# Moving the preparation of the last stage's first x two expert tiles earlier in a fused attention, expert and dense kernel

## What was changed

The scaling, transposes and sums of the first group's x go behind the VectorE work of tiles 38 (half 0) and 39 (half 1), the low parts behind tile 40. The four scalings go from GpSimd to VectorE. The gates are fetched one tile earlier. ScalarE rounds the first x before it loads weight block 1, and rounds block 1 before it loads blocks 2 to 4.

```diff
@@ -403,6 +403,12 @@
             if past(u, 3):
                 return yp[j]
             return (*yp_first, *yp, yp_first[0])[2 * u + j]
+        def with_gate(u, j):
+            n = 4 * (u // 2) + u % 2 + 2 * j
+            return (y_tile(u, j).rearrange("p (c a i) -> p c a i", c=KD, a=4),
+                    gate4[:, :, 2 * n:2 * n + 1].rearrange("p (o a) i -> p o a i", o=1).to_broadcast([P, KD, 4, 32]))
 
         def turned_before(u, j):
 
@@ -546,11 +552,11 @@
                     load_y(1, 0)
                     sp.wait_ge(aux_in, 16 * NROWT)
                     sp.dma_start(gate_rows_d, aux_c.rearrange("p n c -> p (n c)")).then_inc(gate_moved, 16)
-                elif t == NT - 4:
                     sp.wait_ge(gate_moved, 16)
                     for b in range(4):
                         sp.dma_start(gate4[32 * b:32 * b + 32],
                                      gate_rows_d.rearrange("(a j) n -> j a n", a=4)).then_inc(gate_moved, 16)
+                elif t == NT - 4:
                     for n in range(2):
                         sp.wait_ge(fm_dma[n], 2 * FORMS)
                     load_y(1, 1)
@@ -1391,22 +1397,20 @@
                 act.wait_ge(fm_dma[n], FORMS)
             forms_in(act, 0, 0)
             hi_w(0, 0)
+            for q in range(2):
+                for part in range(2):
+                    hi_x(0, q, 0, part)
             last_tile = act.value_load(table[0:1, T_CUM + E - 2:T_CUM + E - 1], min_val=1, max_val=NT)
             act.wait_ge(up_done, last_tile)
             forms_in(act, 0, 1)
+            hi_w(0, 1)
             act.wait_ge(down_done, last_tile + 1)
             act.wait_ge(aux_in, 16 * NROWT)
             for i in range(2, 5):
                 forms_in(act, 0, i)
-            hi_w(0, 1)
-            hi_w(0, 2)
-            hi_x(0, 0, 0, 0)
-            hi_x(0, 0, 0, 1)
-            hi_w(0, 3)
-            hi_w(0, 4)
+            for i in range(2, 5):
+                hi_w(0, i)
             act.activation(act_warm, act_warm, ACT.Sigmoid)
-            hi_x(0, 1, 0, 0)
-            hi_x(0, 1, 0, 1)
             for i in EARLY:
                 hi_w(0, i)
             group(0, 0)
@@ -1797,7 +1801,7 @@
             tile(3, 0)
             tile(4, 1)
             gates_out()
-            with dve.Fori(2, NT // 2 - 1) as r:
+            with dve.Fori(2, NT // 2 - 3) as r:
                 for par in range(2):
                     tile(2 * r + 1 + par, par)
 
@@ -1813,10 +1817,18 @@
                 dve.tensor_tensor(hT[:, 1, at].rearrange("p c k -> p (c k)"), src, hi.bitcast(F32),
                                   ALU.subtract).then_inc(hT_lo, 1)
 
+            def scale_y(q, j):
+                dve.wait_ge(gate_moved, 16 * 5)
+                dve.wait_ge(yp_in[j], 64 * (q + 1))
+                y, by = with_gate(q, j)
+                done(pstep, dve.tensor_tensor(y, y, by, ALU.mult), 4 + 2 * q + j)
             def turn_y(g, q, par, j):
 
                 u = 2 * g + q
-                dve.wait_ge(scaled, 2 * u + j + 1)
+                if past(g, 1):
+                    dve.wait_ge(scaled, 2 * u + j - 3)
                 if j == 0:
                     if q == 0 and past(g, 2):
                         dve.wait_ge(p3_done, NPR * (g - 1))
@@ -1992,24 +2004,20 @@
                 dve.wait_ge(p3_done, m)
                 dve.tensor_tensor(halves(o_sb[2 * par + 1]), halves(bank[q]), cb[:, 0:2, :], ALU.add).then_inc(o_kept, 1)
 
-            for j in range(2):
-                turn_y(0, 0, 0, j)
-            for half in range(2):
-                sub_x(0, 0, 0, half)
-            turn_y(0, 1, 0, 0)
-            relu_h(NT - 2)
-            turn_x(NT - 1, 0)
-            split_x(NT - 1)
-            keep_y(NT - 3)
-            split_h(NT - 2)
-            turn_y(0, 1, 0, 1)
-            for half in range(2):
-                sub_x(0, 1, 0, half)
-            for part in range(2):
-                lo_x(0, 0, 0, part)
+            for t in range(NT - 6, NT - 1):
+                tile(t, 1 - t % 2)
+                if t in (NT - 5, NT - 4):
+                    q = t - NT + 5
+                    for j in range(2):
+                        scale_y(q, j)
+                        turn_y(0, q, 0, j)
+                    for half in range(2):
+                        sub_x(0, q, 0, half)
+                elif t == NT - 3:
+                    for q in range(2):
+                        for part in range(2):
+                            lo_x(0, q, 0, part)
             relu_h(NT - 1)
-            for part in range(2):
-                lo_x(0, 1, 0, part)
             keep_y(NT - 2)
             for half in range(2):
                 split_last(half)
@@ -2225,11 +2233,9 @@
 
             def scale(u, j):
 
-                n = 4 * (u // 2) + u % 2 + 2 * j
                 pool.wait_ge(yp_in[j], 64 * (u + 1))
-                x = y_tile(u, j).rearrange("p (c a i) -> p c a i", c=KD, a=4)
-                by = gate4[:, :, 2 * n:2 * n + 1].rearrange("p (o a) i -> p o a i", o=1).to_broadcast([P, KD, 4, 32])
-                pool.tensor_tensor(x, x, by, ALU.mult).then_inc(scaled, 1)
+                y, by = with_gate(u, j)
+                pool.tensor_tensor(y, y, by, ALU.mult).then_inc(scaled, 1)
 
             def scatter_out(n, par):
 
@@ -2241,15 +2247,11 @@
 
             lo_w(0, 0)
             pool.wait_ge(gate_moved, 16 * 5)
-            for u in range(2):
-                for j in range(2):
-                    scale(u, j)
             lo_w(0, 1)
             scale(2, 0)
-            lo_w(0, 2)
-            lo_w(0, 3)
             scale(2, 1)
-            lo_w(0, 4)
+            for i in range(2, 5):
+                lo_w(0, i)
             lo_w(0, 5)
             scale(3, 0)
             gate_01(0)
```

## The program it belongs to

```python
def _moe_ref(x, expert_emb, tau, w1, w2):
    ...
    for e in range(E):                                  # E = 8
        mask = expert_idx == e
        h = np.maximum(x[mask] @ w1[e], 0.0)            # 512 -> 1024
        out[mask] = gate_w[mask, None] * (h @ w2[e])    # 1024 -> 512

def _moe2_ref(x, w_in, w_out):
    h = x @ w_in                                        # 512 -> 2048
    g = h * (1.0 / (1.0 + np.exp(-h)))
    return g @ w_out                                    # 2048 -> 512
```

## The kernel as it stood

| | |
|---|---|
| median of 3 runs | 1424.74 us (1424.73 to 1424.96) |
| the profiled execution | 1423.25 us, its span 1421.3 us |
| PE busy, whole span | 1377.9 us, 97% |
| DVE / ACT / POOL busy, whole span | 982.9 / 462.0 / 665.2 us |
| PE busy in 632 to 656 us | 24.00 of 24 us, granted clock 1.00 |
| PE busy in 656 to 672 us | 10.92 of 16 us, granted clock 0.89 |
| PE busy in 672 to 720 us | 48.00 of 48 us, granted clock 1.00 |
| POOL busy in 644 to 656 us | 11.53 of 12 us |

### One profiled run, no edit

One profiled execution on the slowest core, in us unless ns is written; L12 is line 12 of the kernel. 1 busy time (PEld: TensorE's weight loads), 2 busy tenths in 40 slices (PEclk: granted clock), 3 DMA queues, 4 the chain that ended last, 5 costly groups with the idle time before them and its releaser, 6 DMA issues. The chain is left out here.

```text
span 1421.3 us, 27711 instructions
## 1 busy us (share of the span) xinstructions
PE 1377.9 (97%) x9507; PEld 1243.4 (87%) x9508; DVE 982.9 (69%) x1413; ACT 462.0 (33%) x681; POOL 665.2 (47%) x522
## 2 busy tenths in 40 slices
PE   7999999999999999998999999999989999999996
PEld 4666778778888888887999999999989999999996
DVE  5888555545555555557987877777898777877773
ACT  4887400330001021103433433434453333333331
POOL 1466707797802871418677777776341101110111
PEclk9999999999999999999999999999999999999998
DMA  9994765886624763544554555454763333333330
GB/s 345 374 355 145 263 159 123 250 264 155 211 71 110 221 206 71 132 99 151 156 130 129 134 135 133 118 140 119 252 226 127 134 124 135 135 130 127 124 119 31
DMA packets 296475, 233.22 MB, mean 164 GB/s; under 512 B 173656, under 2 KB 256984, under 8 KB 288864
## 3 DMA queue, kind: packets, MB, share of 16 engines
q1 hardware_dynamic: 261424, 154.88, 37.5%
q10 hardware_dynamic: 26736, 58.65, 12.2%
q0 software_dynamic: 8256, 18.96, 3.6%
HBM read 145.01 MB, written 87.42 MB: 164 GB/s over the span
## 5 line engine op out<-in xcount | busy, mean ns | idle before, releaser
L855 PE MATMUL ps<-wf,xf 128*128 128x256 f32 x3024 | 365.1, 284 | 4.8 <-DVE xf L1924 4.0
L855 PEld LDWEIGHTS ps<-wf,xf 128*128 128x128 f32 x3024 | 364.5, 193 | 5.4 <-DVE xf L1924 2.8
L855 PE MATMUL ps<-xf,wf 128*128 128x256 f32 x2646 | 319.6, 283 | 0.4 <-ACT cb L1336 0.3
L855 PEld LDWEIGHTS ps<-xf,wf 128*128 128x128 f32 x2646 | 318.3, 192 | 0.9 <-ACT cb L1336 0.8
L855 PE MATMUL ps<-weights,hT 128*128 (+1 forms) x1032 | 243.0, 391 | 4.4 <-DVE hT L1813 4.2
L855 PE MATMUL ps<-weights,xT 128*128 (+1 forms) x1008 | 241.7, 394 | 4.3 <-POOL weights L2071 2.6
L855 PEld LDWEIGHTS ps<-weights,hT 128*128 128x128 f32 x1032 | 194.6, 189 | 45.7 <-issue 5.0
L855 PEld LDWEIGHTS ps<-weights,xT 128*128 128x128 f32 x1008 | 185.8, 188 | 43.7 <-issue 6.9
L2239 POOL DMA_INDIRECT out<-o_sb,tok_u x36 | 39.7, 1104 | 322.4 <-DVE o_sb L1974 263.7
L2071 POOL TENSOR_TENSOR weights<-stage,weights 128x1024 fp32r<-128x1024 f32 x56 | 132.6, 2414 | 114.4 <-ACT weights L1224 114.4
L1224 ACT CAST weights<-stage 128x1024 fp32r<-128x1024 f32 x56 | 57.9, 1051 | 370.6 <-PE ps L855 193.2
(11 more groups left out here) (231 smaller groups left out, 1746.2 us busy)
## 6 DMA issues: line engine op xcount, KB each, us to landing
g_rows<-h SPq DMA_DIRECT2D x144, 256.0 KB, 2.7
raw<-g_rows SPq DMA_DIRECT2D x36, 1024.0 KB, 4.9
stage<-w ACTq DMA_DIRECT2D x53, 512.0 KB, 4.3
w_forms<-fm ACTq DMA_DIRECT2D x16, 896.0 KB
y_rows<-y_sb SPq DMA_DIRECT2D x43, 256.0 KB, 3.6
x_in<-x_rows SPq DMA_DIRECT2D x164, 64.0 KB
wf_f<-w_forms SPq DMA_DIRECT2D x11, 896.0 KB, 5.6
q_sb<-qT SPq DMA_DIRECT2D x8, 1152.0 KB, 9.6
```

Of the source, the lines that this page charges most:

```text
L855: mm = pe.matmul(o, left(a_), right(b_), start=first and n == 0, stop=last and n == 2)
```

## A guess before measuring

TensorE was taken to bound the kernel almost everywhere, so only its idle time and clock count. 3.9 us of waits and 1.6 of clock give 5.5; less 1.2 and 0.3 leaves 4.0: 1420.7 us, range 1418.7 to 1423.0.

## Timing with the edit

The kernel needs nearly the same time, 0.29% less.

| | before | after |
|---|---|---|
| median of 11 runs | 1424.74 us (1422.92 to 1429.80) | 1421.47 us (1419.12 to 1423.15) |
| ratio to before | | 0.9971, 95% interval 0.9961 to 0.9981 |
| span of the profiled execution | 1421.3 us | 1418.2 us |
| the stretch (below) in the profile | 48.10 us | 44.80 us |
| TensorE's waits in the stretch | 0.87, 4.20 us | 0.39, 1.28, 1.53 us |

Single runs of one kernel lie up to 8 us apart (here before: 1422.92 to 1429.80 us), and much of that arises elsewhere in the program: in the 14 profiles tile 40 begins anywhere between 623.9 and 628.1 us. So beside each time stands one number of its profile, called the stretch: from the start of tile 40's up product on TensorE (625.37 us before, 625.49 us after) to the start of the first dense product (673.47 and 670.29 us).

The account below looks back on a forecast made before the run.

Parts of the forecast that it names:

- The main cause: At the last expert tiles, moving VectorE's work on x away removes about 3.9 of 5.07 us of TensorE's waits.
- The clock: Tile 42's down product, 7.20 us against 5.60 for the one before, returns to full clock: another 1.6 us gained.
- The last wait: Before the last down product, 2.4 us of VectorE's chain remain, 1.0 of it TensorE's transpose: a wait of some 1.2 us stays.
- The packets behind tiles 38 and 39: Scalings, transposes and sums take about 6.5 us behind each tile, delaying TensorE about 0.6 us, twice.
- transposes and sums (5.1 us): Part of each new packet behind tiles 38 and 39, beside two row scalings of 0.7 us each.
- The room behind a tile: After tile 40, VectorE's 5.58 us between split and relu plus 0.34 us before TensorE takes x: 5.9 us.
- The low parts behind tile 40: Four low parts take 4.4 to 7 us depending on GpSimd beside them, costing 0.3 us more.
- give-back: Part of the 5.5 us gain lost again: 1.2 us behind tiles 38 and 39, 0.3 us behind tile 40.
- the later weight blocks would not be missed: GpSimd and ScalarE prepare the weight blocks some us later, but these had over 5 us to spare.
- The way to the other side: Scalings and low parts take twice the assumed time, stalls exceed 5 us, clock falls: 1426 us; slower by over 0.2% 0.03.

## Afterwards

### Why the prediction was right, and where its terms were wrong

The stretch below is from the start of tile 40's up product on TensorE to the first dense product: 48.10 us before, 44.80 us after the change. The low parts are the four subtractions that VectorE does for the first group's x. A packet is the work on x that the change puts behind one tile.

**The main cause.** Before the change VectorE's work between tile 40's split of h and tile 42's split took longer than TensorE's products there, and TensorE paid with waits of 0.87 and 4.20 us and a last down product of 7.20 us. Taking the scalings, transposes and sums of the first x out of that stretch removed 3.54 us of waits and 1.50 us of slow clock. The prediction had 3.9 and 1.6. With the low parts alone put back near the end, and the rest left early, the stretch was 42.98 us: moving the rest is the part that pays.

What the forecast did not see is why the work was too long in its old place. GpSimd was subtracting weight blocks at the same time. In the kernel before, with nothing moved on VectorE and GpSimd only held back from blocks 2 to 5 until the low parts were done, the waits fell to one of 1.53 us, the last down product took 5.71 us and the stretch 42.83 us. So the work would have fitted undisturbed. Moving it away is one cure, keeping the other engine still is another; the second cost TensorE 2.89 us of waits in the dense layer, and the kernel took 1421.49 us, as with the change.

**The clock.** That the last down product was slow by the clock was argued from its length. With 3.46 us of its wait filled by unused matmuls it took 5.73 us, in the kernel before, with everything else as it was. Shown.

**The last wait.** Forecast 1.2 us, measured 1.53. The forecast's own terms, 2.4 us less 1.0 for the transpose, give 1.4. From the start of the transpose (662.18 us) to that of the last down product 2.57 us passed, of which 0.35 us lie between the end of VectorE's subtraction (664.40 us) and TensorE's start (664.75 us).

**The packets behind tiles 38 and 39: wrong.** The forecast gave them 6.5 us in a room of 5.9 and so 1.2 us of new waits. They take 4.4 us and cost nothing. The step that failed is "transposes and sums (5.1 us)": that length was read where GpSimd was subtracting a weight block at the same time, and undisturbed they take 3.0. One sum behind tile 40 before, and the same sum behind tile 38 after, where GpSimd is idle:

```profile
642.67 1.41 DVE L1845 TENSOR_TENSOR xf_f<-xf_f 128x256 f32<-128x256 f32 x1
```

```profile
620.16 0.42 DVE L1857 TENSOR_TENSOR xf_f<-xf_f 128x256 f32<-128x256 f32 x1
```

**The room behind a tile: about 0.5 us too large.** The forecast added 0.34 us, from the end of VectorE's work on tile 42's x to TensorE's start on it, as slack. It is none: after the change, when TensorE stood waiting for this x, it began 0.35 us after VectorE's end too (650.85 and 651.20 us). TensorE before the change, tiles 41 and 42:

```profile
636.38 1.03 PE L884 MATMUL ps<-ident,h_sb 128*128 128x128 f32 x8
637.17 5.70 PE L855 MATMUL ps<-weights,xT 128*128 x24
...
648.15 1.04 PE L884 MATMUL ps<-ident,h_sb 128*128 128x128 f32 x8
649.11 5.72 PE L855 MATMUL ps<-weights,xT 128*128 x24
```

Tile 42's up product began 0.96 us after the transpose, tile 41's 0.79 us: it was already 0.17 us late. With three more passes of 0.7 us in tile 39's packet VectorE had 6.60 us between split and relu and the stretch grew by 1.22 us; with five 8.08 us, and 2.6 us beside the clock's part. Both give a room of some 5.4 us. The error did not show, because the packets were shorter than either room; with the forecast's own 6.5 us it would have made 2.2 us of new waits instead of 1.2.

**The low parts behind tile 40: wrong the other way.** Forecast "4.4 to 7 us" and 0.3 us of waits, measured 7.66 us and 1.67 us. The forecast named GpSimd's part in this length and then priced it near the short end: its own 7 us in a room of 5.9 would have been 1.1 us, and in the kernel before the same four had taken 4.07 and 3.15 us. The cause is that VectorE's low parts and GpSimd's subtraction of weight block 1 hold each other up: when GpSimd was made to start after them, the four took 4.09 us, both waits went, the stretch was 42.76 us and the kernel took 1419.13 us. The Trainium skill's page "SBUF — State Buffer", section "Who interferes with whom", says that a VectorE instruction with two SBUF inputs contends with a GpSimd instruction that reads SBUF, while one with at most one such input, outside its two-port modes, does not. The traces agree on both sides: the low parts (two inputs in SBUF) nearly doubled, and the split's subtraction that reads PSUM and SBUF took 1.23 us behind tile 41, beside GpSimd, and 1.23 us behind tile 39, where GpSimd was idle.

**The errors cancel, and that is luck.** 1.5 us of give-back were forecast and 1.67 measured, but in another place. That is why 1420.7 us lies close to the measured 1421.47 us; the forecast's cost column was right in its sum only. What is left, 4.0 us forecast against 3.4 in the profile, is 0.3 us of the last wait, 0.2 of the give-back and 0.1 of the clock.

**The other parts.** Rounding weight block 1 at once, alone, changed nothing that the times show (ratio 1.0005, 0.9991 to 1.0018). The scalings on VectorE are neutral where they now stand (44.53 us of stretch with them back on GpSimd, 44.80 us without) and harmful where the work stood before (1427.67 us, ratio 1.0025). ScalarE's earlier rounding of the first x was not run by itself. That the later weight blocks would not be missed held: after the first dense product begins TensorE runs 60 us without a wait.

**The way to the other side.** The forecast named a way to 1426 us: low parts and scalings of double length, waits of over 5 us and a fall of the clock. The first came true for the low parts; the waits behind tile 40 stayed at 0.39 and 1.28 us and the clock did not fall. It did fall, at a price of 1.6 us, behind waits of 0.96 and 1.27 us, when five more passes stood behind tile 39; by these two profiles the margin was small.

### What to carry to other kernels

A duration read from a trace holds for its neighbours too: before a pass is moved, see what GpSimd and VectorE do at the same time in the old and in the new place, and cost it by a row from a quiet and one from a crowded time. Slack is what remains when the handover between the two engines is taken off: compare with a tile in which nothing was late. When two engines get in each other's way, first try to let one wait until the other's critical passes are done; that one line on top of the change took 2 us more off this stretch. But look how long it holds the waiting engine back: in the kernel without the move it took 5.3 us off the stretch and gave 2.9 us back as waits in the next stage, and the time was no better than with the move.

### What the runs showed of the hardware

- Low parts of 128x1024 and 128x768 took 1.2 and 0.95 us alone and 1.5 to 2.3 us beside GpSimd's subtractions; GpSimd's four passes went from 4.85 to 7.17 us. The loss is on both sides. Passes of VectorE that read PSUM kept their length (the split's subtraction 1.23 us both ways).
- Waits of 0.96 and 1.27 us, with a transpose of 1.1 us between them, were followed by a granted clock of 0.50; waits of 0.39 and 1.28 us, and one of 0.95 us alone, were not. Each fall cost 1.5 to 2 us on a product of 24 matmuls.
- The last wait of 1.5 us, up to 1.80 us where the low parts stood near the end, did not lower the clock in any of the kernels that had it; one of 2.60 us did.
- The same waits don't always end the same way. Late in the dense layer TensorE waits 2.55 and then 2.95 us; behind the second the granted clock stayed at 1.00 when the changed kernel was run again, and was 0.50 (1065 to 1070 us) in the kernel before with only GpSimd's wait. So a fall that one profile shows or lacks is weak evidence by itself.
- Between the end of VectorE's last pass on x or h and the start of the up or down product that waited for it lay 0.34 to 0.35 us (651.20 and 664.75 us after the change, 666.43 before). The transpose that waited for a relu began within 0.1 us of its end (648.77 and 648.83 us).
